# Grouping the small products of a unit, and four inner blocks at a time in the last layers

## What was changed

A unit had five groups of small products on TensorE: rf with the totals (slot 0), kg and the keys' products (slot 1), the levels (slot 5), the keys' transposes (slot 6), and the attention products (slot 8). Now it has three: the rf and totals transposes of the next unit stand in slot 8 ahead of the attention products, the keys' transposes follow the levels in slot 5, and slot 1 stays; for the first unit of a chunk the group of slot 1 is taken ahead of slot 0, with kg in another PSUM bank (FAR for TR). In the last layers four blocks of `hidden` are followed by four of `project`, and the squares have four buffers for two; the two new ones lie where x_hi and x_lo lay before.

```diff
+        late = Region(x_at)
+        q_full = late.put("q_full", [P, 2, TOK])
+        q_hi = late.put("q_hi", [P, 2, TOK], F32R)
+        q_lo = late.put("q_lo", [P, 2, TOK], F32R)
...
+        QUAD = 4
+        def squares(f):
+            k = f % QUAD
+            return [x[:, k % 2, :] for x in ((g_full, g_hi, g_lo) if k < 2 else (q_full, q_hi, q_lo))]
...
-            def attention(c, g, slot):
+            def open_chunk(c):
+                n = c * G
+                transpose_block(kg, tr_kg, FAR, [(blk.sem, blk_after(n, "kG0")), (rd_ready, n + 1)])
+                pe.wait_ge(xlo_ready, c * KC)
+                key_value(n - 1, (G - 1) % 2)
+
+            def attention(c, m, g, slot):
                 n = c * G + g
-                if slot == 1 and g == 0:
-                    pe.wait_ge(xlo_ready, c * KC)
-                if slot == 0 and g > 0:
-                    transpose_block(rf, tr_rf, TR, [(blk.sem, blk_after(n, "rF3")), (kh_ready, n)])
-                    at_least(pe, y_ready, n)
-                    nc.tensor.transpose(psum[0:HD, MISC, TB_COLS], tb[:, :, :], ident[:, :]).then_inc(tr_tb, 1)
-                elif slot == 1:
+                if slot == 1 and g > 0:
                     transpose_block(kg, tr_kg, TR, [(blk.sem, blk_after(n, "kG0")), (td_ready, n + 1)])
                     key_value(n - 1, (g - 1) % 2)
                 elif slot == 5:
                     pair_levels(n)
-                elif slot == 6:
                     transpose_keys(n)
+                elif slot == 8 and g == G - 1:
+                    pe.wait_ge(kh_ready, n + 1)
+                    pe.wait_ge(ysm.sem, ysm.after(n, 7))
+                    pe.wait_ge(y_ready, n)
+                    transpose_x(c, 0)
+                    attend(n, c, g)
                 elif slot == 8:
-                    if g == G - 1:
-                        pe.wait_ge(kh_ready, n + 1)
-                        pe.wait_ge(ysm.sem, ysm.after(n, 7))
-                        pe.wait_ge(y_ready, n)
-                        transpose_x(c, 0)
+                    transpose_block(rf, tr_rf, TR, [(blk.sem, blk_after(n + 1, "rF3")), (kh_ready, n + 1)])
+                    pe.wait_ge(near.sem, near.after(n, 12))
+                    nc.tensor.transpose(psum[0:HD, MISC, TB_COLS], tb[:, :, :], ident[:, :]).then_inc(tr_tb, 1)
                     attend(n, c, g)
...
-                        first = g == 0 and slot == 1
-                        if first:
-                            attention(c, g, slot)
+                        if slot == 0 and g == 0:
+                            open_chunk(c)
                         feed(m, FPU * g + slot // 3, slot % 3)
-                        if not first:
-                            attention(c, g, slot)
+                        attention(c, m, g, slot)
...
             def tile(t, parity, first_tile=False):     # TensorE
-                for f in range(0, F2, 2):
-                    hidden(t, f, parity)
-                    if first_tile and f == 0:
-                        down(NC - 1, F1 - 1)
-                    hidden(t, f + 1, parity)
-                    if f > 0:
-                        project(t, f - 2, first_tile)
-                        project(t, f - 1, first_tile)
-                    elif not first_tile:
-                        project(t - 1, F2 - 2, False)
-                        project(t - 1, F2 - 1, False)
+                for f0 in range(0, F2, QUAD):
+                    for f in range(f0, f0 + QUAD):
+                        hidden(t, f, parity)
+                        if first_tile and f == 0:
+                            down(NC - 1, F1 - 1)
+                    for f in range(f0, f0 + QUAD):
+                        if f0 > 0:
+                            project(t, f - QUAD, first_tile)
+                        elif not first_tile:
+                            project(t - 1, F2 + f - QUAD, False)
...
             def tile(t, parity, first_tile=False, last_tile=False):     # ScalarE
-                    if f == 1 and not first_tile:
+                    if f == QUAD and not first_tile:
                         take_result(t - 1)
                     act.wait_ge(h_done, F + 1)
-                    at_least(act, qlo_ready, F - 1 if f > 0 else F)
+                    at_least(act, qlo_ready, F + 1 - QUAD if f >= QUAD else t * F2)
...
-                    at_least(act, out_done, F - 1 if f > 0 else F)
-                    split_hi(g_hi[:, f % 2, :], g_full[:, f % 2, :], qhi_ready)
+                    if f >= QUAD:
+                        act.wait_ge(out_done, F + 1 - QUAD)
+                    elif not first_tile:
+                        act.wait_ge(out_done, t * F2 + f + 1 - QUAD)
+                    split_hi(s_hi, s_full, qhi_ready)
```

More of the change, by code:

```diff
@@ L113, in build_program @@
         rd_early = Region(common.at - 4 * TOK).put("rd_early", [HD, B, C])
+        late = Region(x_at)
+        q_full = late.put("q_full", [P, 2, TOK])
+        q_hi = late.put("q_hi", [P, 2, TOK], F32R)
+        q_lo = late.put("q_lo", [P, 2, TOK], F32R)
+        assert late.at <= common.at
         g_full = common.put("g_full", [P, 2, TOK])
@@ L906, in project @@
                 pe.wait_ge(qlo_ready, t * F2 + f + 1)
+                _, s_hi, s_lo = squares(f)
                 for j in range(J):
@@ L912, in project @@
                     cols = slice(j * P, (j + 1) * P)
-                    last = three(psum[:, j, 0:DM], g_hi[:, f % 2, cols], g_lo[:, f % 2, cols],
+                    last = three(psum[:, j, 0:DM], s_hi[:, cols], s_lo[:, cols],
                                  w4_hi[:, f, :], w4_lo[:, f, :], f == 0, f == F2 - 1)
@@ L937, in _ @@
                 tile(t2 * 2 + 1, 1)
-            project(NC - 1, F2 - 2, False)
-            project(NC - 1, F2 - 1, False, at_end=True)
+            for f in range(F2 - QUAD, F2):
+                project(NC - 1, f, False, at_end=f == F2 - 1)
         @block.scalar
@@ L1040, in attention @@
                     take_rf(n, TR)
+                    act.wait_ge(y_done, n)
                     take_totals(n, MISC)
@@ L1136, in first_slots @@
             def first_slots(c, m):
+                take_kg(c * G, FAR)
                 feed(m, 0, 1)
-                take_kg(c * G, TR)
                 set_aside(c * G, 3)
@@ L1191, in tile @@
                     F = t * F2 + f
-                    if f == 1 and not first_tile:
+                    s_full, s_hi, _ = squares(f)
+                    if f == QUAD and not first_tile:
                         take_result(t - 1)
                     act.wait_ge(h_done, F + 1)
-                    at_least(act, qlo_ready, F - 1 if f > 0 else F)
+                    at_least(act, qlo_ready, F + 1 - QUAD if f >= QUAD else t * F2)
                     if first_tile and f < 2:
                         act.wait_ge(down_done, NC * F1 - 1 + f)
-                    nc.scalar.activation(g_full[:, f % 2, :], psum[:, h_bank(f), :], ACT.Relu).then_inc(relu_ready, 1)
+                    nc.scalar.activation(s_full, psum[:, h_bank(f), :], ACT.Relu).then_inc(relu_ready, 1)
                     act.wait_ge(q_ready, F + 1)
-                    at_least(act, out_done, F - 1 if f > 0 else F)
-                    split_hi(g_hi[:, f % 2, :], g_full[:, f % 2, :], qhi_ready)
+                    if f >= QUAD:
[3 more added lines that the diff above has]
+                    split_hi(s_hi, s_full, qhi_ready)
                     if first_tile and f == 0:
@@ L1531, in tile @@
                     F = t * F2 + f
-                    if f == 1 and not first_tile:
+                    s_full, s_hi, s_lo = squares(f)
+                    if f == QUAD and not first_tile:
                         take_result(t - 1)
                     dve.wait_ge(relu_ready, F + 1)
-                    nc.vector.scalar_tensor_tensor(g_full[:, f % 2, :], psum[:, h_bank(f), :], 0.0,
-                                                   g_full[:, f % 2, :], op0=ALU.max, op1=MUL).then_inc(q_ready, 1)
+                    nc.vector.scalar_tensor_tensor(s_full, psum[:, h_bank(f), :], 0.0,
+                                                   s_full, op0=ALU.max, op1=MUL).then_inc(q_ready, 1)
                     dve.wait_ge(qhi_ready, F + 1)
-                    split_lo(g_lo[:, f % 2, :], g_full[:, f % 2, :], g_hi[:, f % 2, :], qlo_ready)
+                    split_lo(s_lo, s_full, s_hi, qlo_ready)
                     if f == 8 and not last_tile:
```

## What the kernel has to compute

```python
# r, k, v, w: (4, 8, 768, 48), u: (8, 48)
for t in range(S):
    cur = einsum('bhd,bhe->bhde', u[None] * kt, vt)
    y[:, :, t] = einsum('bhd,bhde->bhe', rt, state + cur)
    state = wt[:, :, :, None] * state + einsum('bhd,bhe->bhde', kt, vt)
x = y.transpose(0, 2, 1, 3).reshape(3072, 384)
x = (sigmoid(x @ w_gate) * (x @ w_val)) @ w_out      # 384 -> 1536 -> 384
h = maximum(x @ w_in, 0)                             # 384 -> 2048
out = (h * h) @ w_out2                               # 2048 -> 384
```

## The kernel as it stood

| what | value |
|---|---|
| median of 3 runs | 1066.7 us (1066.18 to 1067.13) |
| the profiled execution's own time | 1064.42 us |
| its span | 1062.9 us |
| TensorE busy, matmuls | 1033.9 us (97%) |
| VectorE busy | 653.7 us (61%) |
| ScalarE busy | 505.6 us (48%) |
| granted TensorE clock, mean | 0.997 |
| last layers: ScalarE's relu, one (L1198) | 596 ns |
| last layers: VectorE's square, one (L1536) | 687 ns |
| ScalarE's high part, one (L949) | 620 ns |
| VectorE's low part, one (L1471) | 689 ns |

### Profiler output for the unedited kernel

One profiled execution on the slowest core, in us unless ns is written; L12 is line 12 of the kernel. 1 busy time (PEld: TensorE's weight loads), 2 busy tenths in 40 slices (PEclk: granted clock), 3 DMA queues, 4 the chain that ended last, 5 costly groups with the idle time before them and its releaser, 6 DMA issues.

```text
span 1062.9 us, 25961 instructions
## 1 busy us (share of the span) xinstructions
PE 1033.9 (97%) x10320; PEld 890.9 (84%) x10320; DVE 653.7 (61%) x1711; ACT 505.6 (48%) x1134; POOL 6.8 (1%) x34
## 2 busy tenths in 40 slices
PE   7889999999999999999999999999999999999998
PEld 6777778788878878888888888999989999999897
DVE  7999987888788878887876344333324333343333
ACT  6776666556555555556555434332323323233222
POOL 2000000000000000000000000000000000000000
PEclk9999999999999999999999999999999999999999
DMA  6641102111211121121200610101001010010000
GB/s 179 196 136 39 39 17 68 39 39 39 70 39 42 48 59 49 50 54 60 48 17 2 228 69 25 35 1 60 1 1 60 1 60 1 1 59 0 30 0 30
DMA packets 65699, 52.91 MB, mean 50 GB/s; under 512 B 29233, under 2 KB 58033, under 8 KB 65585
## 3 DMA queue, kind: packets, MB, share of 16 engines
q1 hardware_dynamic: 65152, 51.04, 16.4%
q10 hardware_dynamic: 432, 0.30, 0.1%
HBM read 41.88 MB, written 9.44 MB: 48 GB/s over the span
## 4 chain that ended last, share of the span: by engine, by line
PE 79%; DVE 11%; ACT 6%; issue 3%; DVEq 0%; POOL 0%; ACTq 0%; POOLq 0%
PE psum L786 24%; PE psum L788 23%; PE psum L787 23%; ACT rz L974 3%; PE psum L618 2%; DVE rd L1315 1%; PE psum L610 1%; PE psum L694 1%; DVE w_lo L1471 1%; PE psum L699 1%; DVE g_lo L1471 1%; PE psum L728 1%; PE psum L767 1%; DVE state L1386 1%; PE psum L771 1%
## 5 line engine op out<-in xcount | busy, mean ns | idle before, releaser
L949 ACT CAST g_hi<-g_full 128x512 fp32r<-128x512 f32 x168 | 104.2, 620 | 361.6 <-PE psum L788 207.2
L1471 DVE TENSOR_TENSOR g_lo<-g_full,g_hi 128x512 fp32r<-128x512 f32 x168 | 115.8, 689 | 220.4 <-ACT g_hi L949 220.4
L786 PE MATMUL psum<-x_hi,w_hi 128*128 128x512 f32 x432 | 177.4, 411 | 2.3 <-issue 1.3
L788 PE MATMUL psum<-x_hi,w_lo 128*128 128x512 f32 x432 | 169.6, 393 | 0.0
L787 PE MATMUL psum<-x_lo,w_hi 128*128 128x512 f32 x432 | 169.2, 392 | 0.0
L788 PE MATMUL psum<-w_hi,g_lo 128*128 128x384 f32 x384 | 128.9, 336 | 0.0
L786 PE MATMUL psum<-w_hi,g_hi 128*128 128x384 f32 x384 | 128.8, 335 | 0.0
L787 PE MATMUL psum<-w_lo,g_hi 128*128 128x384 f32 x384 | 128.6, 335 | 0.0
L974 ACT ACTIVATE rz<-rd,head_mask 96x256 f32<-96x256 f32 x220 | 100.0, 503 | 21.6 <-DVE rd L1315 21.2
L786 PEld LDWEIGHTS psum<-x_hi,w_hi 128*128 128x128 f32 x432 | 81.5, 189 | 19.8 <-issue 2.1
L1536 DVE SCALAR_TENSOR_TENSOR g_full<-psum,g_full 128x512 f32<-128x512 f32 x96 | 65.9, 687 | 52.1 <-ACT g_full L1198 52.1
(11 more groups left out here) (139 smaller groups left out, 1792.5 us busy)
## 6 DMA issues: line engine op xcount, KB each, us to landing
w_raw<-in_moe_w_out SPq DMA_DIRECT2D x7, 768.0 KB, 7.7
vt<-in_v SPq DMA_DIRECT2D x48, 96.0 KB
vn<-in_v SPq DMA_DIRECT2D x48, 96.0 KB, 2.6
x_scratch<-x_out SPq DMA_DIRECT2D x18, 256.0 KB, 2.3
x_in<-x_scratch SPq DMA_DIRECT2D x6, 768.0 KB, 4.7
out_y<-o_sb SPq DMA_DIRECT2D x5, 768.0 KB, 4.0
rt<-in_r SPq DMA_DIRECT2D x39, 96.0 KB
kt<-in_k SPq DMA_DIRECT2D x39, 96.0 KB
```

What stands on the lines that cost most here:

```text
L786: mm(o, a_hi, b_hi, start=first, stop=False, skip_group_check=True)
L788: return mm(o, a_lo, b_hi, start=False, stop=last, skip_group_check=True)
L949: return nc.scalar.copy(hi, src).then_inc(ready, 1)
L1471: return tt(lo, src, hi.bitcast(F32), SUB).then_inc(ready, 1)
```

## On the chip

Run time stayed within half a per cent, down by 0.29%.

The kernel takes 1063.8 us (median of 13 runs, 1061.94 to 1065.83), against 1066.35 us for the kernel before in 13 runs. The ratio on record is 0.9971, with a 95% interval of 0.9962 to 0.9981: 3.1 us faster (1066.35 x 0.0029; 2.0 to 4.1 us by the interval). It is not the quotient of the two medians, which lie 2.55 us apart.

A forecast was written before the change was run, and what follows sets the result against it. The prediction took TensorE, busy 97% of the span, as the bound. From 1066.7 us it took 2.6 us for the loop and 1.2 us for the last layers, giving 1062.9 us, range 1060.2 to 1065.6 us.

The forecast's parts named there:

- the loop's 2.6 us: Loop: 35 dropped exits at 0.1 us give 3.5 us, counted as 2.6 us because some may come back.
- TensorE sets the time: Whole kernel: TensorE is busy 97% of the span, so only what shortens its own stream counts.
- leaving a group of small products costs about 0.1 us: Loop: the first large product behind levels or key transposes delays its successor to 0.34 or 0.32 us, for 0.23.
- The price of a step between two small kinds: Loop: if this step is free the gain is 3.5 us; some may come back, so 2.6 us is counted.
- the last layers gain 1.2 us: Last layers: halving 48 rounds of the two kinds of large product saves about 24 x 0.05 us.
- no new wait would appear: Moved groups and last layers: four buffers drain the bursts in time; key copies and weights are ready by then.
- the bursts of ScalarE: Tile and chunk boundaries: squares wait for projections four blocks back; 1 us lost at each gives about 1072 us; slower 0.06.

## Looking back

### Why the prediction was right, and where a term was off

The main cause of the 3.1 us is that TensorE, which bounds the kernel, changes less often between kinds of product. Two of the moves carry it. The key transposes put behind the levels, alone, took the kernel from 1065.99 to 1063.98 us (ratio 0.9983, 0.9972 to 0.9993) and a unit from 24.30 to 24.18 us. Four blocks at a time in the last layers, alone, gave a ratio of 0.9987 (0.9973 to 1.0000) and shortened those layers from 401.90 to 400.20 us. Both together gave 0.9960, with an interval of 0.9937 to 0.9983 that holds the 0.9971 of the whole change.

The gain came inside the range forecast, which ran from 1.1 to 6.5 us, although its larger term, the loop's 2.6 us, was about twice what the traces show. The wide range covered that; the mechanism was not right in each step.

Point by point:

- That TensorE sets the time, and only its own stream counts: right but for the first chunk of the loop (below). It is busy 97% of the span before and after.
- That leaving a group of small products costs about 0.1 us: right for the first product, and a little low in all. The first large product behind the levels held its successor back to 0.34 us and behind the key transposes to 0.32 us, for a pace of 0.23 us, and the exits that stayed still cost that after the change. The next few products are late too: with the key transposes moved alone, the 27 large products between the levels and the attention products took 0.17 us less.
- That 35 dropped exits bring 2.6 us in the loop: too large, and wrong in how it was shared. This is the term that was mis-sized. It counted the rf transposes ahead of the attention products like the key transposes. Without the move of the key transposes and with the last layers as before, that move and the new opening of a chunk left a unit at 24.29 us and the kernel at a ratio of 1.0003 (0.9991 to 1.0016): what the dropped exit and the shorter entry save, the step from the totals transpose to the attention products takes back, 0.20 us for 0.03 us to a large product. The trace before had this price: four transposes of y took 0.53 us ahead of attention products and 0.35 us ahead of a large product. The price of a step between two small kinds was named as a doubt and put at a quarter of the gain; for this move it was all of it. The keys' move gave more than its share, 0.12 us in a unit, with a step of only 0.07 us. Over chunks two to four the whole change gained 1.0 us, a third of a us each. The last chunk can't be compared in that trace, because of its clock; with the loop's moves alone it took 174.81 us for 175.08, 0.3 us less. In sum that is about 1.3 us for the 2.6 us forecast, before what the first chunk takes back.
- The first chunk of the loop was counted like the others. There TensorE waits for ScalarE and VectorE, which also prepare the weights: at a full clock it took 105.25 us with the keys' move alone and 105.37 us with the last layers alone changed, 0.12 us less, where four plain units gain 0.5 us. The other moves of the loop made it longer: the rf and totals transposes and the opening of the chunk, moved alone, took it to 105.70 us, for 105.32 us before, each with one stretch at 1.2 GHz near 114 us. Which wait makes the 0.4 us is not worked out.
- That the last layers gain 1.2 us from half as many rounds at 0.05 us: right in kind, and the whole change gained 1.26 us there, but the agreement in size is partly luck. The price of a round is 0.07 us: four blocks took 16.76 us in four rounds, 16.62 us in two and 16.55 us in one. 24 rounds fewer give 1.7 us, which four blocks alone did gain, and 0.4 us of it was lost again in the whole change (next point). Alternating one block at a time with the same four buffers made the last layers longer, 403.47 us for 401.90, so the number of rounds counts, and not the slack that the buffers give.
- That no new wait would appear: nearly right. In the trace of the whole change the first hidden product of one tile waited 0.3 us longer than before for VectorE's square of the last block before it (it started 0.63 us behind the product ahead of it, where it was 0.35 us at the same boundary before). The stretch of the last layers was 0.4 us longer than with the four blocks alone, and this wait is most of it. Whether the first chunk's 0.4 us is a wait too is open.
- That the bursts of ScalarE might cost 1 us at each tile boundary: they didn't. A tile boundary cost about 0.28 us before, and the same with four blocks alone.

As the traces have them, the two terms of the sum are 1.3 us each, less about 0.4 us in the first chunk: some 2.2 us. The timed runs say 3.1 us, with an interval of 2.0 to 4.1 us. What lies between is not resolved. With all the moves of the loop and the last layers as before, the kernel was timed at 1.0001 (0.9988 to 1.0014) although its trace is 1.2 us shorter over chunks two to four. Its runs had a mean granted clock of 0.9943, against 0.9955 for the kernel before beside them, which is worth up to 1.3 us, and its first chunk was longer, 106.89 us for 105.32 with one more stretch at half clock. Either can hide what was looked for.

The Trainium skill's page TensorEngine Tiling (Array Packing), section Key Properties, says that changing the tiling mode, and not merely the tile, drains TensorE. The traces agree in kind: the steps between full-array transposes and products on 32 columns (the profile's tiles 128*96 and 96*32) cost 0.18 us behind the totals transpose and 0.07 us around the key transposes. Going from large products into the levels took 0.32 us from start to start (367.27 to 367.59 us in the trace before), into the key transposes 0.24 us (371.35 to 371.59), for a pace of 0.23. They also show a small price where the tile stays 128*128, between products of 512 and of 384 columns, 0.07 us a round.

### What to carry to other kernels

Where TensorE is the bound, count the changes between kinds of product, and price each pair of kinds from start to start in the trace: an exit to the large products, an entry, and a step between two small kinds all cost 0.05 to 0.2 us here, and a move only pays by the difference. Group small products with neighbours in the pair that is cheap (levels and key transposes), and leave the others where they are. Look for the new pair in the trace before the change: here it stood at the end of each chunk, with its 0.18 us. For effects of a tenth of a per cent compare stretches of equal clock, each part by itself, since the profile's span can point the other way.

### What the runs showed of the hardware

- The span of the faster kernel's profile was 1.4 us longer than before. The granted clock tells why: 0.97 for 1.00 between 65 and 100 us, 0.98 for 1.00 between 500 and 590 us. In the latter TensorE was busy 89.70 of 90.00 us, but ahead of the fall to 1.2 GHz at 500.9 us stood a wait: TensorE had idled 1.06 us for ScalarE and then run the levels' 128 small products, 2.29 us busy of 3.50. With four blocks alone the fall at 297.6 us came behind 1.31 us of the same wait. Not each such wait is followed by a fall: with the key transposes moved alone, in one unit 2.0 us lay from start to start ahead of the levels, and the clock stayed at 2.4 GHz throughout the loop.
- Large products of different length in turn, on the same tile of the array and with no gap between their starts, still cost 0.07 us a round. The loss doesn't sit at the change itself (0.17 us from the last short product to the first long one, its usual pace) but in the products behind it. With four blocks at a time, the first nine products of `hidden` are followed after 0.224 to 0.236 us (0.231 in the mean) and the later ones after 0.227 us, also where the next block's PSUM bank begins; of `project` the second to sixth after 0.175 to 0.185 us, and those from the seventh on after 0.173 to 0.174 us. In sum, 12 products of a projection take 2.10 us and 48 take 8.35 us, where 4 x 2.10 is 8.40; 9 hidden products take 2.09 us and 36 take 8.20 us, where 4 x 2.09 is 8.36.
- The first hidden product behind the wait at a tile boundary keeps its successor back to 0.34 us for 0.23 (985.18 to 985.52 us with four blocks alone), the same as behind the levels.
